# Loads, last scores and weight steps ahead of a first layer, rearranged

## The chip, the cores and the metric

One core of one Trainium2 chip. The metric is the device time of one execution in microseconds (us); the kernel before has a median of 1098.0 us over three runs (1097.93 to 1098.51).

## The reference

```python
# q, k, v: 6016 x 256
qn = q / (norm(q, axis=1) + 1e-6); kn = k / (norm(k, axis=1) + 1e-6)
a = softmax(kn.T @ qn / tau)                       # 256 x 256
x = v @ a
h = x @ w_in                                       # 6016 x 2048
g = where(h >= 1, h, where(h <= -1, 0, (h + 1) ** 2 / 4))
x = g @ w_out                                      # 6016 x 256
xn = x / sqrt(mean(x * x) + 1e-6) * rms_g
out = (silu(xn @ w_gate) * (xn @ w_val)) @ w_out2  # inner 1536
```

## The kernel before, in words

The 6016 rows of q and k are 47 blocks of 128. They are loaded in chunks of `RCH` blocks by SP; `qk_loaded[c]` counts both. TensorE multiplies each block's k, in two halves of 128 columns (`a` = 0, 1), by its q and sums into two banks. ScalarE squares each chunk, in two buffers, and VectorE adds the squares into `sumsq`; four small matmuls of it with ones are the norms. ScalarE's root, VectorE's reciprocal and a diagonal matrix give, by a matmul with ones, the row of inverse q norms (`QROW_BANK`). ScalarE scales the scores by the k norms (`scaled`), VectorE multiplies by the row, takes a maximum for each half, and ScalarE takes the exponential into `e_sb`. TensorE transposes `e_sb` (L1333), VectorE copies it to `eT_sb` (L974).

The attention is folded into the first layer: v @ a @ w_in is v @ (a @ w_in). `make_w1(p)` (L1194) makes a @ w_in for pair p of 128-column units, eight pairs in all, into banks 4 to 7; ScalarE copies it out with the softmax divisor (`w1_copy`, two copies a pair).

Both layers use Strassen's scheme with seven products for a 2 x 2 block product (`ORDER`: p1, p2, p7, p6, p4, p5, p3). So both operands need sums of blocks: `w1_sums` and `xc_sum`, four instructions each on VectorE. Each operand is then split into a rounded high part (`w1_high`, `xc_high`, `wo1_high` on ScalarE) and the rest (`w1_low`, `xc_low`, `wo1_low` on VectorE), and a product is three matmuls: high by high, rest by high, high by rest (L1224 to L1226). x is v in windows `T` of 1024 tokens. The first window is loaded as `v0_raw`, transposed by TensorE (L1308) and copied out by ScalarE; later ones come as `vstage` and are transposed by VectorE (`transpose_v`).

The first layer runs over `n1`, that is window T and pair p. Products whose bank is needed again are copied by ScalarE (`spare`: s1, s7, s2) and combined by VectorE (`combine`, L788). `relu`, `square` and `maximum` make g in two halves, `g_high` and `g_low` split it, and `piece1` (L1242 to L1244) multiplies it by w_out, one pair late, between the products of the next pair. Each engine works through an order written out by hand; semaphores alone tie them. In window 0 the orders also hold the weight steps of later pairs and, for window 1, the transposes and sums of v.

Ahead of the layer, TensorE's order is: scores, with the transposes of v behind chunk 7; the norms; two warming matmuls (`keep_warm`); the q row; six warming; the transposes; three warming; w1 of pairs 0, 1 and 2.

```python
            for n1 in range(N1):
                T, p = divmod(n1, PAIRS1)
                done = 0
                for name in ORDER:
                    if T == 0 and name == "p1":
                        pe.wait_ge(w1_split, p + 2 if p else 1)
                    if n1 == 0 and name == "p7":
                        pe.wait_ge(w1_split, 2)
```

## Time and profile before

| what | value |
|---|---|
| median of 3 runs | 1098.0 us |
| the profiled execution | 1098.53 us |
| its span, first to last instruction | 1096.7 us |
| TensorE matmul busy | 1086.5 us, 99% of the span |
| VectorE busy | 869.7 us, 79% |
| ScalarE busy | 800.6 us, 73% |
| mean granted TensorE clock | 1.000 |

Each kernel's page has the busy time of each engine, the chain that ended last, and the costliest groups. PE is TensorE's matmuls, PEld its weight loads, DVE VectorE, ACT ScalarE, SPq the queue of SP, which issues loads. A matmul with fp32 operands appears as two records. Durations of matmuls are modelled and overlap, so the distance of their starts counts. L numbers are lines of the kernel before.

### The profile page before, as it was taken

How to read it: one execution, taken by the hardware profiler on the slowest of the kernel's cores; microseconds unless marked ns; L12 is line 12 of the kernel's file. 1: busy time of each engine (PE TensorE's matmuls, PEld its weight loads, DVE VectorE, ACT ScalarE, POOL GpSimd, SP SyncE). 2: the span in 40 equal slices, each digit the busy share in tenths (PEclk: the TensorE clock that was granted, in tenths of full speed). 3: DMA queues.
4: the chain of work that ended last, by engine and by line, in shares of the span. 5: the costliest groups of instructions: out<-in, count | busy, mean ns of one | idle time of the engine just before them, and what ended most of it. 6: DMA issues, size and time to landing. Idle time of an engine off the chain costs nothing.

```text
span 1096.7 us, 14355 instructions
## 1 busy us (share of the span) xinstructions
PE 1086.5 (99%) x4970; PEld 908.5 (83%) x4970; DVE 869.7 (79%) x1271; ACT 800.6 (73%) x1149; POOL 2.3 (0%) x13
## 2 busy tenths in 40 slices
PE   8999999999999999999999999999999999999998
PEld 7877888888888888888888888888888888888998
DVE  5878888887887887889999888787877878777665
ACT  5678898898898898897887666567567556556554
POOL 0000000000000000000000000000000000000000
PEclk9999999999999999999999999999999999999999
DMA  9910112002002000003222010111111002011012
GB/s 341 315 25 1 22 37 58 1 20 58 1 20 53 1 20 20 1 30 106 58 92 58 1 39 20 20 37 39 37 20 39 11 10 53 1 20 20 1 20 54
DMA packets 109018, 48.77 MB, mean 44 GB/s; under 512 B 85266, under 2 KB 99218, under 8 KB 108946
## 3 DMA queue, kind: packets, MB, share of 16 engines
q1 hardware_dynamic: 108946, 47.86, 15.8%
q8 instruction: 39, 0.64, 0.2%
q14 instruction: 33, 0.27, 0.1%
HBM read 35.52 MB, written 12.32 MB: 44 GB/s over the span
## 4 chain that ended last, share of the span: by engine, by line
PE 95%; DVE 2%; ACT 1%; DMA 1%; issue 1%; SPq 0%; DVEq 0%; ACTq 0%
PE ps L1224 17%; PE ps L1226 17%; PE ps L1225 17%; PE ps L1242 8%; PE ps L1244 8%; PE ps L1243 8%; PE ps L1264 5%; PE ps L1263 5%; PE ps L1265 5%; PE ps L1299 3%; PE ps L1284 1%; PE ps L1288 1%; PE ps L1286 1%; PE ps L1194 1%; DMA qk_sb<-in_k_dram 1%
## 5 line engine op out<-in xcount | busy, mean ns | idle before, releaser
L430 ACT ACTIVATE s<-ps 128x512 f32<-128x512 f32 (+1 forms) x360 | 210.2, 588 | 35.5 <-PE ps L1226 21.5
L1224 PE MATMUL ps<-xc_hi,wc_hi 128*128 128x512 f32 (+1 forms) x504 | 195.6, 388 | 0.1
L1225 PE MATMUL ps<-xc_lo,wc_hi 128*128 128x512 f32 (+1 forms) x504 | 194.3, 386 | 0.0
L1226 PE MATMUL ps<-xc_hi,wc_lo 128*128 128x512 f32 (+1 forms) x504 | 194.3, 385 | 0.0
L1242 PE MATMUL ps<-g_hi,wo_hi 128*128 128x512 f32 (+1 forms) x384 | 150.2, 391 | 0.4 <-DVE g_lo L804 0.2
L430 ACT ACTIVATE h_hi<-cg 128x512 fp32r<-128x512 f32 (+1 forms) x144 | 88.3, 619 | 83.1 <-DVE cg L902 80.1
L1243 PE MATMUL ps<-g_lo,wo_hi 128*128 128x512 f32 (+1 forms) x384 | 148.1, 386 | 0.0
L1244 PE MATMUL ps<-g_hi,wo_lo 128*128 128x512 f32 (+1 forms) x384 | 148.0, 386 | 0.0
L788 DVE TENSOR_TENSOR h_sb<-ps,s 128x512 f32<-128x512 f32 (+1 forms) x144 | 97.8, 679 | 59.0 <-PE ps L1226 58.3
L804 DVE TENSOR_TENSOR g_lo<-h_sb,g_hi 128x1024 fp32r<-128x1024 f32 (+1 forms) x96 | 114.9, 1197 | 10.3 <-ACT g_hi L430 9.3
L882 DVE TENSOR_TENSOR h_lo<-cg,h_hi 128x512 fp32r<-128x512 f32 (+1 forms) x144 | 97.5, 677 | 30.1 <-ACT h_hi L430 26.4
L788 DVE TENSOR_TENSOR cv<-ps,s 128x512 f32<-128x512 f32 (+1 forms) x108 | 73.2, 678 | 58.3 <-PE ps L1226 52.0
L430 ACT ACTIVATE g_hi<-h_sb 128x1024 fp32r<-128x1024 f32 (+1 forms) x96 | 99.8, 1040 | 24.8 <-DVE h_sb L795 14.4
L1224 PE MATMUL ps<-xc_hi,w1c_hi 128*128 128x512 f32 (+1 forms) x288 | 112.3, 390 | 0.7 <-DVE h_sb L788 0.5
L1224 PEld LDWEIGHTS ps<-xc_hi,wc_hi 128*128 128x128 f32 x504 | 94.7, 188 | 20.9 <-ACT s L430 1.8
L1225 PE MATMUL ps<-xc_lo,w1c_hi 128*128 128x512 f32 (+1 forms) x288 | 111.2, 386 | 0.0
L1226 PE MATMUL ps<-xc_hi,w1c_lo 128*128 128x512 f32 (+1 forms) x288 | 111.2, 386 | 0.0
L1226 PEld LDWEIGHTS ps<-xc_hi,wc_lo 128*128 128x128 f32 x504 | 94.6, 188 | 17.9
L1225 PEld LDWEIGHTS ps<-xc_lo,wc_hi 128*128 128x128 f32 x504 | 94.7, 188 | 16.9
L485 ACT ACTIVATE q_sb<-q_sb 128x1024 f32<-128x1024 f32 (+1 forms) x96 | 99.8, 1039 | 1.5
L480 ACT ACTIVATE q_sb<-h_sb 128x1024 f32<-128x1024 f32 (+1 forms) x96 | 79.9, 832 | 22.6 <-DVE h_sb L788 22.2
L788 DVE TENSOR_TENSOR cg<-ps,s 128x512 f32<-128x512 f32 (+1 forms) x108 | 72.7, 677 | 27.7 <-PE ps L1226 26.1
(130 smaller groups left out, 1859.6 us busy)
## 6 DMA issues: line engine op xcount, KB each, us to landing
qk_sb<-in_q_dram SPq DMA_DIRECT2D x10, 512.0 KB, 10.2
qk_sb<-in_k_dram SPq DMA_DIRECT2D x10, 512.0 KB, 10.5
y_scratch<-y_sb SPq DMA_DIRECT2D x10, 512.0 KB, 3.0
xraw<-y_scratch SPq DMA_DIRECT2D x10, 512.0 KB, 4.3
out_dram<-outT_sb SPq DMA_DIRECT2D x80, 64.0 KB, 1.9
vstage<-in_v_dram SPq DMA_DIRECT2D x64, 64.0 KB, 2.4
wo_raw<-in_moe_w_out_dram SPq DMA_DIRECT2D x7, 512.0 KB, 9.5
w_in_raw<-in_moe_w_in_dram SPq DMA_DIRECT2D x4, 512.0 KB, 12.1
```

Of the source, the lines that this page charges most:

```text
L430: return nc.scalar.activation(dst, src, ACT.Copy, **kw)
L480: nc.scalar.activation(dst, src, ACT.Relu, bias=0.5, scale=0.5).then_inc(relu_ready, 1)
L485: nc.scalar.activation(q_sb[:, rows, 0:n], q_sb[:, rows, 0:n], ACT.Square).then_inc(square_ready, 1)
L788: nc.vector.tensor_tensor(dst, ps[:, bank, 0:n], spare[:, 0:n], ALU.add).then_inc(ready, 1)
L804: nc.vector.tensor_tensor(g_lo[:, rows, 0:n], h_sb[n1 % 2][:, rows, 0:n], g_hi[:, rows, 0:n].bitcast(F32), ALU.subtract).then_inc(g_lo_rea ...
L882: nc.vector.tensor_tensor(h_lo[:, f, cell], cg[:, f, cell], h_hi[:, f, cell].bitcast(F32), ALU.subtract).then_inc(h_lo_ready, 1)
L1224: nc.tensor.matmul(dst, w_h, x_h, start=p in ("p1", "p2", "p7"), stop=False, skip_group_check=True)
L1225: nc.tensor.matmul(dst, w_h, x_l, start=False, stop=False, skip_group_check=True)
L1226: nc.tensor.matmul(dst, w_l, x_h, start=False, stop=True, skip_group_check=True).then_inc(made[p], 1)
L1242: nc.tensor.matmul(dst, wo1_hi[:, u, cols], g_hi[:, qt, 0:n], start=start, stop=False)
L1243: nc.tensor.matmul(dst, wo1_hi[:, u, cols], g_lo[:, qt, 0:n], start=False, stop=False)
L1244: last = nc.tensor.matmul(dst, wo1_lo[:, u, cols], g_hi[:, qt, 0:n], start=False, stop=stop)
```

## The change

1. `RCH` becomes 1, 1, 2, 2, 2, 3, 3, seven fours, 2, 2, 1. ScalarE issues the k loads of chunks 0 to 2, first in its queue; SP issues all others. v is loaded behind the last k, and the first quarter of w_out ahead of the second half of w_in.
2. TensorE makes the scores of all but the last three chunks (five blocks), then the norms, the transposes of v, the last five blocks for half 0, the q row, the five blocks for half 1. The six warming matmuls go.
3. ScalarE copies the q row to memory, and VectorE scales scores by both norms in one instruction. Transpose, copy and w1 are made by halves: `make_w1_half(0, 0)` and `(1, 0)` need half 0 alone.
4. All `xc_sum`, `xc_high` and `xc_low` of window 0 move from under the scores to behind the norms; those of p5 and p3 on ScalarE and of p3 on VectorE into pair 0.
5. The w1 and wo1 steps are spread: in pair 0 ScalarE has all copies but that of pair 7, and the sums and splits stand in pairs 1 to 6. `piece1` of pair 0 waits for all w1 copies. On VectorE the steps in pairs 1 to 7, beside the sums and splits of x, are: pair 1 a transpose, `w1_low(2)`, `w1_sums(5)`; pair 2 a transpose, `w1_low(3)`, `wo1_low(1)`; pair 3 a transpose, `w1_low(4)`, `w1_low(5)`; pair 4 a transpose, `w1_sums(6)`, `wo1_low(2)`; pair 5 `wo1_low(3)`, `w1_low(6)`, `w1_sums(7)`, and the first sum of x; pair 6 `w1_low(7)`, two sums and a split of x; pair 7 a sum and three splits.

```diff
-    RCH = [1, 1, 2] + [RB] * ((NB - 5) // RB) + [2, 1]
+    RCH = [1, 1, 2, 2, 2, 3, 3] + [RB] * ((NB - 19) // RB) + [2, 2, 1]
     RAT = [sum(RCH[:i]) for i in range(len(RCH))]
     NC = len(RCH)
     FC = F1 // BANK
...
-                for i, src in enumerate((q_v, k_v)):
-                    sp.dma_start(qk_sb[:, i, RAT[c]:RAT[c] + nb, :],
-                                 src[:, RAT[c]:RAT[c] + nb, :]).then_inc(qk_loaded[c], 16)
-                if c == 4:
+                rows = slice(RAT[c], RAT[c] + nb)
...
+            sp.dma_start(v0_raw[:], v[0, 0:WIDE, :].rearrange("(b p) c -> p b c", p=P)).then_inc(v0_loaded, 16)
+
+            def load_wo1(i):
+                sp.dma_start(wo1_raw[:, 4 * i:4 * i + 4, :], wo1_v[:, 4 * i:4 * i + 4, :]).then_inc(wo1_loaded[i], 16)
+
             for c in range(FC):
+                if c == 2:
+                    load_wo1(0)
                 sp.dma_start(w_in_raw[:, :, c * BANK:(c + 1) * BANK],
                              w_in_v[:, :, c * BANK:(c + 1) * BANK]).then_inc(w_in_loaded[c], 16)
-            for i in range(4):
-                sp.dma_start(wo1_raw[:, 4 * i:4 * i + 4, :], wo1_v[:, 4 * i:4 * i + 4, :]).then_inc(wo1_loaded[i], 16)
-            sp.wait_ge(scored, NC)
+            for i in range(1, 4):
+                load_wo1(i)
+            sp.wait_ge(scored, CT)
             sp.wait_ge(squared, NC)
...
+            for c in range(3):
+                rows = slice(RAT[c], RAT[c] + RCH[c])
+                act.dma_start(qk_sb[:, 1, rows, :], k_v[:, rows, :]).then_inc(qk_loaded[c], 16)
...
-            act.wait_ge(scale_ready, 1)
-            act.wait_ge(scored, NC)
             for a in range(CT):
-                copy(scaled[:, a, :], ps[:, a, 0:C], scale=k_scale[:, a:a + 1]).then_inc(scaled_ready, 1)
+                act.wait_ge(v0_filled, a + 1)
+                copy(xraw[:, 2 * a:2 * a + 2, :],
+                     ps[:, V0_BANK + 2 * a:V0_BANK + 2 * a + 2, :]).then_inc(v0_copied, 1)
+            act.wait_ge(qrow_filled, 1)
+            copy(qrow[:], ps[:, QROW_BANK, 0:C]).then_inc(qrow_ready, 1)
+            xc_high(0, "p1")
+            xc_high(0, "p2")
...
             w1_copy(0)
+            xc_high(0, "p7")
             w1_high(0, 0)
+            xc_high(0, "p6")
+            w1_high(0, 1)
+            xc_high(0, "p4")
             w1_copy(1)
-            w1_high(0, 1)
-            w1_copy(2)
-            w1_high(1)
...
+                else:
+                    w1_copy(2)
+                    xc_high(0, "p5")
+                    w1_high(1)
                 spare(s7, "p7", c22_ready, n1, n, 3, s7_ready)
                 if n1 == 0:
+                    xc_high(0, "p3")
+                if T == 0 and p in (5, 6):
+                    w1_high(p + 1)
+                spare(s2, "p6", c21_ready, n1, n, n1 % 2, s2_ready)
+                if n1 == 0:
                     w1_copy(3)
-                spare(s2, "p6", c21_ready, n1, n, n1 % 2, s2_ready)
+                    w1_high(2)
+                if n1 == 2:
+                    w1_high(4)
+                if n1 == 3:
...
             last.then_inc(diag_ready, 1)
-            nc.vector.tensor_scalar(k_scale, inv_norms[:, CT:2 * CT], inv_tau, None, ALU.mult).then_inc(scale_ready, 1)
-            dve.wait_ge(qrow_filled, 1)
+            step(nc.vector.tensor_scalar(k_scale, inv_norms[:, CT:2 * CT], inv_tau, None, ALU.mult))
+            xc_sum(0, 0)
+            dve.wait_ge(qrow_ready, 1)
             for a in range(CT):
-                dve.wait_ge(scaled_ready, a + 1)
-                step(nc.vector.tensor_tensor(scores[:, a, :], ps[:, QROW_BANK, 0:C], scaled[:, a, :], ALU.mult))
+                dve.wait_ge(scored, a + 1)
+                step(nc.vector.scalar_tensor_tensor(scores[:, a, :], ps[:, a, 0:C], k_scale[:, a:a + 1], qrow[:],
+                                                    ALU.mult, ALU.mult))
+                if a == 1:
+                    copy_eT(0)
                 nc.vector.tensor_reduce(neg_max[:, a:a + 1], scores[:, a, :], axis=AX_X, op=ALU.max,
                                         negate=True).then_inc(max_ready, 1)
+                if a == 0:
+                    xc_low(0, "p1")
+            xc_sum(0, 1)
+            xc_sum(0, 2)
+            copy_eT(1)
             dve.wait_ge(exp_ready, CT)
             step(nc.vector.tensor_scalar(e_sum1, e_sum, 1e-9, None, ALU.add))
             nc.vector.reciprocal(inv_sum, e_sum1).then_inc(sum_ready, 1)
-            dve.wait_ge(eT_filled, 1)
-            nc.vector.tensor_copy(eT_sb[:], ps[:, ET_BANK, :].rearrange("p (a i) -> p a i", a=CT)).then_inc(eT_ready, 1)
-            for p in ORDER[5:7]:
-                xc_low(0, p)
+            xc_sum(0, 3)
+            xc_low(0, "p2")
             w1_sums(0)
             w1_low(0, 0)
             w1_low(0, 1)
+            xc_low(0, "p7")
             w1_sums(1)
-            w1_low(1)
-            wo1_low(0)
+            xc_low(0, "p6")
+            xc_low(0, "p4")
+            xc_low(0, "p5")
+            w1_sums(2)
 
...
+                else:
+                    w1_low(1)
                     w1_sums(3)
-                    w1_low(2)
-                    w1_low(3)
+                if n1 == 4:
+                    w1_sums(6)
+                if n1 == 5:
+                    w1_low(6)
...
+                    if p == 1:
+                        w1_low(2)
+                        w1_sums(5)
                     if p == 2:
+                        w1_low(3)
                         wo1_low(1)
                     if p == 3:
-                        w1_low(6)
-                        w1_low(7)
-                    if p in (4, 5):
-                        wo1_low(p - 2)
-                    if p in (4, 5):
-                        transpose_v(1, 2 * p - 7)
+                        w1_low(4)
+                        w1_low(5)
+                    if p == 4:
+                        wo1_low(2)
+                    if p == 5:
+                        w1_sums(7)
+                        xc_sum(1, 0)
                     if p == 6:
-                        for i in range(1, 4):
-                            xc_sum(1, i)
+                        xc_low(1, "p1")
...
                     nc.tensor.matmul(ps[:, 7, 0:P], ones[:], ones[:], start=True, stop=True)
 
+            def make_w1_half(p, a):
+                cols = slice(p * C, (p + 1) * C)
+                if p % 2 == 0 and a == 0:
+                    pe.wait_ge(w_in_loaded[p // 2], 16)
+                if p == 0:
+                    pe.wait_ge(eT_ready, a + 1)
...
                 if T == 0 and i == 0 and p % 2 == 0:
                     pe.wait_ge(wo1_split, p // 2 + 1)
...
+            for a in range(CT):
+                for b in range(2 * NCH):
+                    bank = V0_BANK + 2 * a + b // NCH
+                    last = nc.tensor.transpose(ps[:, bank, (b % NCH) * P:(b % NCH + 1) * P],
+                                               v0_raw[:, b, a * P:(a + 1) * P], ident[:])
+                last.then_inc(v0_filled, 1)
+            for c in range(LATE, NC):
+                pe.wait_ge(qk_loaded[c], 32)
+            for b in range(RAT[LATE], NB):
+                last = score(b, 0)
+            last.then_inc(scored, 1)
             pe.wait_ge(diag_ready, 1)
             for a in range(CT):
                 last = nc.tensor.matmul(ps[:, QROW_BANK, a * P:(a + 1) * P], ones[:], diag[:, a, :], start=True,
                                         stop=True)
             last.then_inc(qrow_filled, 1)
-            keep_warm(6)
-            for a in range(CT):
-                pe.wait_ge(exp_ready, a + 1)
-                for b in range(CT):
-                    last = nc.tensor.transpose(ps[:, ET_BANK, b * C + a * P:b * C + (a + 1) * P],
-                                               e_sb[:, a, b * P:(b + 1) * P], ident[:])
-            last.then_inc(eT_filled, 1)
+            for b in range(RAT[LATE], NB):
+                last = score(b, 1)
+            last.then_inc(scored, 1)
+            pe.wait_ge(v0_copied, 2)
+            keep_warm(2)
+            transpose_e(0)
             keep_warm(3)
-            pe.wait_ge(eT_ready, 1)
-            make_w1(0)
-            make_w1(1)
+            make_w1_half(0, 0)
+            transpose_e(1)
+            make_w1_half(1, 0)
+            make_w1_half(0, 1)
+            make_w1_half(1, 1)
             make_w1(2)
 
             for n1 in range(N1):
```

TensorE, from the norms to the softmax; `ones` against itself is warming, `sumsq` the norms, `ident` a transpose, `diag` the q row. Before:

```order
L1299 MATMUL ps<-qk_sb_54 128x256 [waits qk_loaded14]
L1299 MATMUL ps<-qk_sb_54 128x256
L1318 MATMUL ps<-ones_50,sumsq_57 128x1 [waits added]
L1318 MATMUL ps<-ones_50,sumsq_57 128x1 x3
L1185 MATMUL ps<-ones_50 128x128 [waits v0_copied]
L1185 MATMUL ps<-ones_50 128x128
L1326 MATMUL ps<-diag_58,ones_50 128x128 [waits diag_ready]
L1326 MATMUL ps<-diag_58,ones_50 128x128
L1185 MATMUL ps<-ones_50 128x128 x6
L1333 MATMUL ps<-ident_49,e_sb_61 128x128 [waits exp_ready]
L1333 MATMUL ps<-ident_49,e_sb_61 128x128
L1333 MATMUL ps<-ident_49,e_sb_61 128x128 [waits exp_ready]
```

Now:

```order
L1375 MATMUL ps<-ones_50,sumsq_57 128x1 [waits added]
L1375 MATMUL ps<-ones_50,sumsq_57 128x1 x3
L1384 MATMUL ps<-ident_49,v0_raw_56 128x128 [waits const_ready,v0_loaded]
L1384 MATMUL ps<-ident_49,v0_raw_56 128x128 x15
L1360 MATMUL ps<-qk_sb_54 128x256 [waits qk_loaded16,qk_loaded15,qk_loaded14]
L1360 MATMUL ps<-qk_sb_54 128x256 x4
L1394 MATMUL ps<-diag_58,ones_50 128x128 [waits diag_ready]
L1394 MATMUL ps<-diag_58,ones_50 128x128
L1360 MATMUL ps<-qk_sb_54 128x256 x5
L1233 MATMUL ps<-ones_50 128x128 [waits v0_copied]
L1233 MATMUL ps<-ones_50 128x128
L1257 MATMUL ps<-ident_49,e_sb_61 128x128 [waits exp_ready]
```

The wait for `added` stands ahead of ten score matmuls, five on either side of the q row.

VectorE, from the factor for the k norms (`small` at L963; behind it now at L986) to the weights' sums. Before:

```order
L963 TENSOR_SCALAR small<-small 128x2
L967 TENSOR_TENSOR scores<-ps,scaled 128x256 [waits scaled_ready,qrow_filled]
L968 TENSOR_REDUCE small<-scores 128x1 [waits chain]
L967 TENSOR_TENSOR scores<-ps,scaled 128x256 [waits scaled_ready]
L968 TENSOR_REDUCE small<-scores 128x1 [waits chain]
L971 TENSOR_SCALAR small<-small 128x2 [waits exp_ready]
L972 RECIPROCAL small<-small 128x2 [waits chain]
L974 COPY eT_sb<-ps 128x512 [waits eT_filled]
L782 TENSOR_TENSOR xc_lo<-xraw,xc_hi 128x512 [waits xc_hi_ready] x2
L737 TENSOR_TENSOR w1c_raw_80<-w1c_raw_80 128x128 [waits w1_copied]
```

Now:

```order
L800 TENSOR_TENSOR xraw<-xraw 128x512 [waits v0_copied,chain]
L991 SCALAR_TENSOR_TENSOR scores<-ps,small,qrow 128x256 [waits scored,qrow_ready]
L995 TENSOR_REDUCE small<-scores 128x1 [waits chain]
L806 TENSOR_TENSOR xc_lo<-xraw,xc_hi 128x512 [waits xc_hi_ready]
L991 SCALAR_TENSOR_TENSOR scores<-ps,small,qrow 128x256 [waits scored]
L950 COPY eT_sb<-ps 128x2x128 [waits eT_filled,chain]
L995 TENSOR_REDUCE small<-scores 128x1
L800 TENSOR_TENSOR xraw<-xraw 128x512 [waits xsum_ready,v0_copied] x2
L950 COPY eT_sb<-ps 128x2x128 [waits eT_filled]
L1003 TENSOR_SCALAR small<-small 128x2 [waits exp_ready]
L1004 RECIPROCAL small<-small 128x2 [waits chain]
L800 TENSOR_TENSOR xraw<-xraw 128x512 [waits xsum_ready,v0_copied]
```

Steps of x (`xraw`, `xc_lo`) stand between those of the softmax, and the copy of half 0 stands ahead of the maximum of half 1.

ScalarE, from the table load to the weights' splits. Before:

```order
L430 ACTIVATE scaled<-ps,small 128x256 [waits scored,scale_ready]
L430 ACTIVATE scaled<-ps,small 128x256
L578 ACTIVATE e_sb,small<-scores,small 128x256 [waits max_ready] x2
L430 ACTIVATE wo_hi<-wo_raw 128x1024 [waits wo1_loaded0]
L430 ACTIVATE w1c_raw_80<-ps,small 128x2x128 [waits w1_filled,sum_ready]
L430 ACTIVATE w1c_raw_80<-ps,small 128x2x128
L430 ACTIVATE w1c_hi_64<-w1c_raw_80 128x256 [waits w1_copied]
L430 ACTIVATE w1c_raw_81<-ps,small 128x2x128 [waits w1_filled]
L430 ACTIVATE w1c_raw_81<-ps,small 128x2x128
L430 ACTIVATE w1c_hi_64<-w1c_raw_80 128x640 [waits w1sum_ready]
```

Now:

```order
L436 ACTIVATE xraw<-ps 128x1024 [waits v0_filled] x2
L436 ACTIVATE qrow<-ps 128x256 [waits qrow_filled]
L436 ACTIVATE xc_hi<-xraw 128x512 [waits v0_copied] x2
L586 ACTIVATE e_sb,small<-scores,small 128x256 [waits max_ready] x2
L436 ACTIVATE wo_hi<-wo_raw 128x1024 [waits wo1_loaded0]
L436 ACTIVATE w1c_raw_80<-ps,small 128x2x128 [waits w1_filled,sum_ready]
L436 ACTIVATE w1c_raw_80<-ps,small 128x2x128
L436 ACTIVATE xc_hi<-xraw 128x512 [waits xsum_ready]
L436 ACTIVATE w1c_hi_64<-w1c_raw_80 128x256 [waits w1_copied]
L436 ACTIVATE xc_hi<-xraw 128x512 [waits xsum_ready]
L436 ACTIVATE w1c_hi_64<-w1c_raw_80 128x640 [waits w1sum_ready]
L436 ACTIVATE xc_hi<-xraw 128x512 [waits xsum_ready]
```

Two copies of v and two splits of x stand ahead of the exponentials, and splits of x between the weight steps.

## Rows read from the trace of the kernel before

**Rows 1.** The page, chain that ended last, share of the span by engine.
```profile
PE 95%; DVE 2%; ACT 1%; DMA 1%; issue 1%; SPq 0%; DVEq 0%; ACTq 0%
```
**Rows 2.** Windows of the whole run: start:end, length, busy us (x instructions) by engine.
```profile
0.00:10.53 10.53, 7.16 (x28) 5.92 (x29) 3.52 (x4) 3.82 (x6) 2.26 (x13) 1.00 0.79 259
...
27.90:50.20 22.30, 22.30 (x114) 19.62 (x112) 20.59 (x23) 15.44 (x16) 0.00 (x0) 1.00 1.00 361
50.20:56.70 6.50, 4.91 (x37) 4.10 (x37) 4.04 (x15) 4.54 (x10) 0.00 (x0) 1.00 0.63 100
...
62.20:80.10 17.90, 16.95 (x74) 13.20 (x73) 14.19 (x31) 14.72 (x26) 0.00 (x0) 1.00 0.00 0
80.10:104.70 24.60, 24.56 (x106) 19.56 (x107) 22.12 (x32) 21.41 (x29) 0.00 (x0) 1.00 0.00 1
...
129.00:1000.00 871.00, 870.80 (x3857) 720.24 (x3857) 709.01 (x1026) 654.32 (x937) 0.00 (x0) 1.00 0.13 32
```
**Rows 3.** Timeline, 0 to 28 us: start us, us, engine, line, what (idle before).
```profile
0.74 0.39 SPq L351 DMA_DIRECT2D qk_sb<-in_q_dram  x1
...
3.71 2.44 PE L1299 MATMUL ps<-qk_sb 128*128 128x256 f32 x8
...
6.71 1.99 PE L1299 MATMUL ps<-qk_sb 128*128 128x256 f32 x8 [0.56 <-DMA qk_sb<-in_k_dram]
...
10.53 17.53 PE L1299 MATMUL ps<-qk_sb 128*128 128x256 f32 x80 [1.82 <-DMA qk_sb<-in_k_dram]
```
**Rows 4.** Chain that ended last, 28 to 62 us: start us, us, what.
```profile
28.07 1.75 PE ps L1308 x16
...
50.17 0.80 PE ps L1318 x8
...
56.73 5.45 PE ps L1194 x24
```
**Rows 5.** DMA view, first line after the slices: windows 0 to 6 and 0 to 38 us.
```profile
DMA packets 867, 1.09 MB, mean 182 GB/s; under 512 B 91, under 2 KB 603, under 8 KB 867
...
DMA packets 5710, 13.59 MB, mean 358 GB/s; under 512 B 763, under 2 KB 2525, under 8 KB 5709
```
**Rows 6.** Timeline of ScalarE and VectorE under the scores.
```profile
15.95 1.92 ACT L559 ACTIVATE squares<-qk_sb 128x2048 f32<-128x2048 f32 x1 [0.72 <-DMA qk_sb<-in_k_dram]
...
17.90 5.11 DVE L932 TENSOR_TENSOR sumsq<-sumsq,squares 128x1024 f32<-128x1024 f32 x4 [0.15 <-ACT squares L559]
...
48.65 0.69 DVE L944 TENSOR_TENSOR sumsq<-sumsq,squares 128x512 f32<-128x512 f32 x1
```
**Rows 7.** Groups by line and shape, 0 to 62 us: count | busy us, mean ns | idle before.
```profile
L782 DVE TENSOR_TENSOR xc_lo<-xraw,xc_hi 128x512 fp32r<-128x512 f32 x7 | 4.5, 685 | 0.0
...
L430 ACT ACTIVATE xc_hi<-xraw 128x512 fp32r<-128x512 f32 x7 | 4.0, 620 | 1.1 <-DVE xraw L776 1.1
```
**Rows 8.** Timeline, pair 0 and the start of pair 1.
```profile
58.82 0.84 ACT L430 ACTIVATE w1c_raw<-ps,small 128x256 f32<-128x256 f32 x2 [2.42 <-PE ps L1194]
...
75.79 0.47 PE L1224 MATMUL ps<-xc_hi,w1c_hi 128*128 128x512 f32 x1 [0.50 <-DVE h_sb L788]
...
80.08 0.50 PE L1242 MATMUL ps<-g_hi,wo_hi 128*128 128x512 f32 x1 [0.23 <-DVE g_lo L804]
```
**Rows 9.** Timeline of VectorE, pair 2.
```profile
90.56 0.68 DVE L788 TENSOR_TENSOR h_sb<-ps,s 128x512 f32<-128x512 f32 x1
...
93.57 1.23 DVE L804 TENSOR_TENSOR g_lo<-h_sb,g_hi 128x1024 fp32r<-128x1024 f32 x1 [0.42 <-ACT g_hi L430]
95.18 0.69 DVE L788 TENSOR_TENSOR h_sb<-ps,s 128x512 f32<-128x512 f32 x1 [0.39 <-PE ps L1226]
...
96.92 1.09 DVE L753 TENSOR_TENSOR w1c_lo<-w1c_raw,w1c_hi 128x896 fp32r<-128x896 f32 x1
97.92 1.22 DVE L733 TENSOR_TENSOR wo_lo<-wo_raw,wo_hi 128x1024 fp32r<-128x1024 f32 x1
...
100.28 0.69 DVE L788 TENSOR_TENSOR h_sb<-ps,s 128x512 f32<-128x512 f32 x1
```

151 lines of the change are left out of this document (78 added, 73 removed).

## The prediction

> **What bounds the kernel now.** I read first the shares of the chain that ended last: TensorE holds 95% of the span and every other engine 2% or less [rows 1]. Then the busy time by stretch [rows 2]: from 129 to 1000 us TensorE is busy 870.80 of 871.00 us, so all that lies behind the first window of tokens only starts earlier or later with what is ahead of it. From 62.20 to 80.10 us it is busy 16.95 of 17.90 us. The two stretches with holes are the first 10.53 us (7.16 busy, and 12 of those records are warming matmuls) and 50.20 to 56.70 us (4.91 busy, most of it warming). The change is ahead of the first layer, so I count in one coin: TensorE's time. It can win only holes and warming matmuls there, and lose only by new holes.
>
> The instructions in order of time show the first hole [rows 3]. The first score chunk starts at 3.71 us, eight records take 2.44 us, then come waits of 0.56 and 1.82 us for k; from 10.53 us on 80 records take 17.53 us, 0.219 us each, without a hole. A block of 128 rows is four records, 0.874 us. The chain [rows 4] shows the second: scores end at 50.17 us, the first w1 matmul starts at 56.73 us, and the 6.56 us between hold norms (0.80 us), a table load on ScalarE, and the softmax row on ScalarE and VectorE in turn.
>
> **Term 1, the start of the scores.** SP needs 0.39 to 0.43 us for each load, two for each chunk; the first one begins at 0.74 us [rows 3]. Now ScalarE issues k of chunks 0 to 2, so the first four blocks are issued by about 2.1 us and not 3.5, and the next chunks hold 2, 2, 3, 3 blocks and not 4, 4. ScalarE pays three issues, some 1.3 us by SP's rows (no row shows its own), ahead of its table load; its first square waits for the first load anyway: hidden. But bytes bound this too: 1.09 MB moved in the first 6 us [rows 5], and the first stretch has 259 GB/s at a DMA share of 0.79 where the third has 361 at 1.00 [rows 2]. I walk the landings, as estimates: the third chunk, with it four blocks or 1.05 MB, released TensorE at 6.71 us [rows 3] when about 1.3 MB had moved. With 0.15 MB more under way early, landings are some 3.1, 4.25, 6.1, 7.65, 9.3, 11.7, 13.8 and 16.8 us. TensorE then computes 3.15 to 4.0, 4.3 to 5.2, 6.15 to 11.4, and 11.75 to 17.0 us for block 14. Before, block 14 ended at 10.53 + 10 x 0.874 = 19.27 us. The gain is 2.3 us; with landings in strict order of bytes the same walk gives 3.0. I take 2.6, between the two. The ends: all holes gone is 0.56 + 1.82 + 0.7 (2.44 less eight records) + 0.5 = 3.6; only SP's issue time, with landings held by bytes, 1.0. The Trainium skill, DMA: Bandwidth & Descriptors (Rules for kernel authors), says that loads spread over issuing engines run on the same 16 DMA engines and that only issue time is saved, which is usually small beside the transfer. By it term 1 would be its low end, 1.0; the share of 0.79 agrees with it only in part, since a fifth of the engines' time is still free there.
>
> **Term 2, from the last score to the w1 weights.** TensorE now does 42 blocks, the norms, the 16 transposes of v (1.75 us [rows 4], before in the middle of the scores: no change in its sum), the last five blocks for the first half of the rows (2.19 us), the q row, the same blocks for the second half (2.19 us). It reaches the norms at 50.17 - 2.6 - 1.75 - 4.37 = 41.45 us. Is the sum of squares there? VectorE adds eight blocks in 5.11 us [rows 6], 0.64 a block; bytes come at about 0.655 us a block. 13.59 MB had moved by 38 us [rows 5]; without v in front, 1.05 MB or 2.6 us, and with the better start, the last q and k land near 34.7 us. The chunk that ScalarE takes up at 15.95 us was added by 20.45 [rows 6]; with a pipeline of some 5 us behind the last landing the sum ends near 39.8 us. In the old order it ended at 49.34 us [rows 6], 0.8 us ahead of the norms; 1.6 us of margin is left, so no wait.
>
> Norms end at 42.25, the diagonal is ready 2.0 us after their start by the old rows, 43.45 us, and TensorE needs it at 46.2: hidden behind v and the first half. So is the table load. The q row ends at 46.65, the second half at 48.85 us. Meanwhile ScalarE copies v (2 us from 43.9), the q row (0.45) and splits p1 and p2 of x (0.62 each [rows 7]) until 48.55; VectorE scores half 0, takes its maximum, splits p1. The exponential of half 0 runs 48.55 to 49.25, its transpose and copy until 50.2, the first w1 half starts at 50.35 us. Half 1 is scored at 49.5, its maximum comes behind the copy at 50.65, exponential to 51.4, transpose, two subtractions of x and the copy until 52.5. TensorE fills with the half-made w1 of pairs 0 and 1, short of work for some 0.8 us, and has made three pairs at 56.2 us. Before: 56.73 + 5.45 = 62.18 us. From norms to there: 14.75 us, of which 1.75 + 4.37 + 5.45 = 11.57 is work that was done before too, so 3.18 us are left where 50.17 to 56.73 had 6.56. The gain is **3.4 us**. Ends: 1.9, when the chain of half 1, with x's steps queued between its own on VectorE, comes 1.5 us later; 4.2, with no hole in the half-made w1.
>
> **Term 3, pair 0.** The x splits (seven of 0.685 us on VectorE, seven of 0.62 us on ScalarE [rows 7]) and four subtractions, once under the scores, now stand between the weight steps. Queued ahead of the copy of p7's product on ScalarE are two w1 copies (0.84 each [rows 8]), p5's split and w1's split; I get that copy at 61.9 us and TensorE asking at 60.9: a new hole of 1.0. Gone are the hole of 0.5 at 75.79 us and some of those ahead of 80.08 us [rows 8], since the splits of pairs 2 and 3 no longer stand ahead of the third combination. From the third w1 to the fourth product of pair 1 the old trace takes 18.9 us for 76 records (17.3 us), 1.6 lost; my walk has 1.5 lost. **Gain 0.1**, ends -2.0 and +1.3.
>
> **Term 4, pairs 1 to 7.** VectorE gets 3.3 us more in them: one `w1_sums` (four short subtractions, about 1.1) and two `w1_low` (1.09 each [rows 9]) that were in pair 0. One pair is 45 records or 10.24 us on TensorE. In pair 2 the combinations at 90.56 and 100.28 us are 9.72 us apart with two splits between them and 0.81 us idle [rows 9]. Records overlap by some 0.08 us, so a pair without extras costs 6.8 us, and pairs 1 to 4 with 2.9 to 3.1 us come to 9.8; pair 5 with 4.26 to about 10.9. What pair 5 has too much, 0.7 us, fits into the 0.5 to 1 us by which, in my walk, a pair's splits are early. So I take **0**; ends -2.5 (idle time as in rows 9 stays in each pair) and +0.3. The loads behind q and k are 5.2 MB, 13 us at 0.4 MB a microsecond: the last lands near 48 us and the first use of w_in is at 50.35: nothing.
>
> **Sum.** 2.6 + 3.4 + 0.1 + 0 = 6.1 us. The profiled execution took 1098.53 us with a span of 1096.7, 0.5 above the median of 1098.0; against the median I forecast **1091.9 us**, and a span of 1090.6.
>
> **Rivals.**
> (a) Bytes hold the start. For it: the first stretch moves 259 GB/s with a share of 0.79, so small pieces are slow themselves, and TensorE wants 0.262 MB each 0.874 us, 300 GB/s. Against it: the four-block chunks that made TensorE wait to 10.53 us are split. Term 1 is 1.0: 1.0 + 3.4 + 0.1 = 4.5, 1093.5 us. Chance 0.17. This is what the Trainium skill's rule of Term 1 amounts to.
> (b) New holes behind the scores: the x steps in the queues of ScalarE and VectorE delay half 1 and pair 0. For it: no row shows them there, and both queues are in order. Against it: the walk fits them into waits for TensorE. Terms 2 and 3 at 1.9 and -1.4: 2.6 + 1.9 - 1.4 = 3.1, 1094.9 us. Chance 0.13.
> (c) More is won, no hole in pair 0 and all landings in time: 3.2 + 3.8 + 0.8 + 0.2 = 8.0, 1090.0 us. Chance 0.10.
> (d) Slower: VectorE sets the pace of pairs 1 to 7. It is filled 22.12 of 24.60 us from 80.10 us on already [rows 2], and 3.2 us of extras a pair follow. Above 10.24 us a pair every microsecond is TensorE's too; 6.1 us are eaten at 11.1 us a pair, and slower by over 0.2% starts at 11.45. With 11.5, that is no overlap of records (10.2), the 0.8 idle and half a microsecond of new waits, 7 x 1.26 = 8.8 are lost: 1100.7 us. Against it: the 9.72 us measured with 2.3 of extras. Chance 0.03.
> (e) The sum of squares is late. It decides from 41.45 us on, and each microsecond costs one; at 43 us the result is 1093.5 us. The margin speaks against it. Chance 0.05.
> (f) The moved parts give nothing, each hole reappears in the next wait: 1098 us. Chance 0.02.
> The forecast has the remaining 0.50. Two runs of this kernel are told from each other at about 0.2%, 2.2 us. So faster by over that 0.95, within it 0.02, slower 0.03. The range of 1090.0 to 1095.0 leaves out (d), (f), and the outer parts of (b), (c) and the ends.
>
> **What would show it.** First score record near 3.2 us, 14 blocks done near 17 us, norms near 41.5 us with no wait for the sum, granted clock 1.00 in all stretches, no hole between the norms and the end of the scores, first w1 record near 50.4 us, first product of pair 0 near 56.3, first matmul of layer one's second product near 73.7 us where it was 80.08, and a distance of 10.24 us from pair to pair. A wait of TensorE for the added squares, one for ScalarE's copies over 1.5 us, or combinations more than 10.3 us apart in pairs 1 to 7 would prove the step with that name wrong.

## The result and the profile after

The changed kernel takes 1095.48 us (median of 13 runs, 1094.63 to 1095.83), the kernel before 1098.17 us in the same series (13 runs). The ratio is 0.9973, 95% interval 0.9964 to 0.9981: faster by 2.7 us, where 6.1 were forecast. The profiled execution has a span of 1093.7 us where before had 1096.7. The time is 0.5 us outside the range, on the side of too little gain.

First the busy time of the changed kernel by stretch (columns as in [rows 2]):

```profile
0.00:10.53 10.53, 7.49 (x32) 6.54 (x33) 3.78 (x5) 5.09 (x7) 2.26 (x13) 1.00 0.80 270
43.20:62.00 18.80, 18.68 (x104) 16.03 (x105) 12.97 (x33) 13.76 (x28) 0.00 (x0) 1.00 0.67 158
62.20:80.10 17.90, 17.80 (x80) 14.62 (x79) 15.59 (x29) 16.86 (x28) 0.00 (x0) 1.00 0.00 1
129.00:1000.00 871.00, 868.95 (x3847) 717.98 (x3846) 706.38 (x1021) 651.37 (x936) 0.00 (x0) 1.00 0.12 31
```

Three things against [rows 2]. The first 10.53 us hold 7.49 us of matmuls where they held 7.16, or 32 records for 28: one block of 128 rows more, which is 0.87 us of work. From 62.20 to 80.10 us the holes are gone, 17.80 for 16.95. But from 129 to 1000 us TensorE is busy 868.95 us and not 870.80: there is a hole of 1.85 us that was not there, in the stretch that the prediction had called full. Pair 7 of the first window lies in it. The granted clock is 1.00 throughout.

The timeline of the changed kernel, 0 to 9 us (start us, us, engine, line, what, idle before), is to be read against [rows 3]:

```profile
0.73 1.38 ACTq L564 DMA_DIRECT2D qk_sb<-in_k_dram  x3
0.74 1.82 SPq L351 DMA_DIRECT2D qk_sb<-in_q_dram  x4
...
3.73 2.10 PE L1360 MATMUL ps<-qk_sb 128*128 128x256 f32 x8
...
7.88 1.35 PE L1360 MATMUL ps<-qk_sb 128*128 128x256 f32 x5 [2.05 <-DMA qk_sb<-in_k_dram]
```

All k of the first four blocks is asked for by 2.1 us, as the change intends, and yet the first scores start where they started (3.71 before), and blocks 3 and 4, the third chunk, come at 7.88, later than before's 6.71. What is won is that no wait of 1.82 us for four blocks follows. The DMA view of the first 9 us has the loads (count, KB each, median us from issue to landing), and below them the same load of the kernel before:

```profile
qk_sb<-in_k_dram ACTq DMA_DIRECT2D x2, 128.0 KB, 2.7
...
qk_sb<-in_k_dram ACTq DMA_DIRECT2D x1, 256.0 KB, 6.2
```

```profile
qk_sb<-in_k_dram SPq DMA_DIRECT2D x1, 256.0 KB, 3.6
```

The load that TensorE waits for, ScalarE's third, took 6.2 us from issue to landing; SyncE's took 3.6 before. It was not a lack of bytes. What had moved by 6.71 us, first in the kernel before and then in the changed one, and in the changed one by 7.86 us, when the third chunk was there:

```profile
DMA packets 935, 1.34 MB, mean 200 GB/s; under 512 B 96, under 2 KB 608, under 8 KB 935
...
DMA packets 1019, 1.35 MB, mean 201 GB/s; under 512 B 105, under 2 KB 617, under 8 KB 1019
...
DMA packets 1262, 1.79 MB, mean 228 GB/s; under 512 B 132, under 2 KB 644, under 8 KB 1262
```

The chain that ended last in the changed kernel, 43 to 58 us (start us, us, what), answers to [rows 4]:

```profile
43.18 0.79 PE ps L1375 x8
43.97 1.81 PE ps L1384 x16
45.77 2.16 PE ps L1360 x10
47.94 0.44 PE ps L1394 x4
48.38 2.16 PE ps L1360 x10
...
51.88 1.10 PE ps L1242 x4
...
57.79 0.50 PE ps L1286
58.29 0.24 PE ps L1287
```

Norms (L1375), transposes of v, the last five blocks for half 0, q row, half 1, warming matmuls, the first w1 half at 51.88, the first product of pair 0 at 57.79 us. A product behind a wait, as here, is shown with a longer first matmul (0.50 us) than one in a stream, so the lead is read from its second matmul, L1287. In the chain of the kernel before that is L1225:

```profile
62.41 0.23 PE ps L1225
```

The difference is 4.12 us.

Then pair 7. First the kernel before, TensorE's first products of pair 7 and of the next two pairs, in its timeline:

```profile
139.25 0.39 PE L1224 MATMUL ps<-xc_hi,w1c_hi 128*128 128x512 f32 x1
...
149.66 0.39 PE L1224 MATMUL ps<-xs_hi,w1c_hi 128*128 128x512 f32 x1
...
160.01 0.39 PE L1224 MATMUL ps<-xs_hi,w1c_hi 128*128 128x512 f32 x1
```

The same products of the changed kernel, with its two stalls between them:

```profile
133.63 0.39 PE L1286 MATMUL ps<-xc_hi,w1c_hi 128*128 128x512 f32 x1
...
135.44 0.39 PE L1288 MATMUL ps<-xc_hi,w1c_lo 128*128 128x512 f32 x1
135.96 0.50 PE L1286 MATMUL ps<-xc_hi,w1c_hi 128*128 128x512 f32 x1
...
142.67 0.50 PE L1306 MATMUL ps<-g_hi,wo_hi 128*128 128x512 f32 x1 [1.60 <-DVE g_lo L828]
...
146.23 0.39 PE L1286 MATMUL ps<-xs_hi,w1c_hi 128*128 128x512 f32 x1
...
156.59 0.39 PE L1286 MATMUL ps<-xs_hi,w1c_hi 128*128 128x512 f32 x1
```

The lead over before is 5.62 us at the start of pair 7 and 3.43 at the next pair: 12.60 us where before took 10.41. ScalarE and VectorE of the changed kernel in that place show who waits for whom:

```profile
138.46 0.69 DVE L812 TENSOR_TENSOR h_sb<-ps,s 128x512 f32<-128x512 f32 x1 [0.28 <-PE ps L1288]
139.07 0.68 DVE L800 TENSOR_TENSOR xraw<-xraw 128x512 f32<-128x512 f32 x1
139.78 0.63 ACT L436 ACTIVATE xc_hi<-xraw 128x512 fp32r<-128x512 f32 x1 [1.95 <-DVE xraw L800]
140.32 1.04 ACT L436 ACTIVATE g_hi<-h_sb 128x1024 fp32r<-128x1024 f32 x1
141.39 1.23 DVE L828 TENSOR_TENSOR g_lo<-h_sb,g_hi 128x1024 fp32r<-128x1024 f32 x1 [1.65 <-ACT g_hi L436]
```

VectorE makes the fourth sum of x for the next window (L800, `xc_sum(1, 3)`) behind the second combination of the pair (L812), which waits for a product. ScalarE has `xc_high(1, "p7")` at the head of its queue, waits 1.95 us for that sum, and behind it stands g's second split, whose input had been ready. VectorE's `g_lo` waits 1.65 us for the split, and TensorE 1.60 us for `g_lo`. The sum needed nothing of the combination; only the order put it there.

The lead over before, by matching matmuls: 0.87 us at the norms (before's 50.17 less the 1.75 and 4.37 us of work that now stands behind them is 44.05, now 43.18), 4.12 at the first product, 5.78 at the fourth product of pair 1 (81.05 and 75.27 us in the chains that ended last), 5.62 at pair 7, 3.43 behind it, 3.0 at the end.

### The profile page after: what moved, and what is told of

The parts are those of the page before. It is cut to its first block, busy times and chain, and to the rows that moved or that the text cites. A ratio compares the mean times of both kernels' runs of the same rounds, so it can differ in the third digit from the quotient of the medians.

```text
span 1093.7 us, 14343 instructions
## 1 busy us (share of the span) xinstructions
PE 1084.4 (99%) x4958; PEld 906.5 (83%) x4958; DVE 869.7 (80%) x1273; ACT 799.7 (73%) x1150; POOL 2.3 (0%) x13
## 4 chain that ended last, share of the span: by engine, by line
PE 96%; DVE 2%; DMA 1%; ACT 1%; issue 1%; ACTq 0%; DVEq 0%
PE ps L1286 17%; PE ps L1288 17%; PE ps L1287 17%; PE ps L1306 8%; PE ps L1307 7%; PE ps L1308 7%; PE ps L1327 5%; PE ps L1328 5%; PE ps L1329 5%; PE ps L1360 4%; PE ps L1242 1%; PE ps L1348 1%; PE ps L1352 1%; PE ps L1350 1%; DMA qk_sb<-in_k_dram 1%
## 5 line engine op out<-in xcount | busy, mean ns | idle before, releaser
L1287 PE MATMUL ps<-xc_lo,wc_hi 128*128 128x512 f32 (+1 forms) x504 | 194.3, 385 | 0.0
L812 DVE TENSOR_TENSOR h_sb<-ps,s 128x512 f32<-128x512 f32 (+1 forms) x144 | 97.8, 680 | 60.1 <-PE ps L1288 59.6
L812 DVE TENSOR_TENSOR cv<-ps,s 128x512 f32<-128x512 f32 (+1 forms) x108 | 73.1, 678 | 58.5 <-PE ps L1288 52.3
L1287 PE MATMUL ps<-xc_lo,w1c_hi 128*128 128x512 f32 (+1 forms) x288 | 111.1, 386 | 0.0
L1287 PEld LDWEIGHTS ps<-xc_lo,wc_hi 128*128 128x128 f32 x504 | 94.7, 188 | 16.8
L812 DVE TENSOR_TENSOR cg<-ps,s 128x512 f32<-128x512 f32 (+1 forms) x108 | 72.8, 678 | 27.5 <-PE ps L1288 25.5
```

What stands on the lines that cost most here:

```text
L812: nc.vector.tensor_tensor(dst, ps[:, bank, 0:n], spare[:, 0:n], ALU.add).then_inc(ready, 1)
L1287: nc.tensor.matmul(dst, w_h, x_l, start=False, stop=False, skip_group_check=True)
```

## The experiments

Each is the changed kernel with the edit shown. "Norms" is the start of the eight norm matmuls in the chain, the same code in all of them. In the six profiles with the changed start and full clock it lay between 42.39 and 43.43 us, so one profile tells a difference of 1 us there, not one of 0.5. "The length of pair 7" is the distance from its first product to the first of the next pair: 10.41 us before, 12.60 in the changed kernel.

**1. SyncE issues all loads.**

```diff
-            for c in range(3):
-                act.dma_start(qk_sb[:, 1, rows, :], k_v[:, rows, :]).then_inc(qk_loaded[c], 16)
...
-                if c >= 3:
+                if c >= 0:
```

> The changed kernel with one part undone: SP issues the three early k loads again, each behind its q. Theory A (ScalarE's k of chunk 2 took 6.2 us to land, because what SP had issued meanwhile shares the DMA engines with it): chunk 2 lands near 6.5 us and not 7.86, TensorE's norms start 0.8 to 1.4 us earlier than 43.18, total 1094.3. Rival B (small pieces are slow whoever issues them): chunk 2 lands at 7.9 us again, total 1095.5. Rival C (ScalarE's issue did help, only less): first chunks land later, total 1096.3.

Measured: 1095.34 us (before 1099.03 in this series), ratio 0.9963, interval 0.9949 to 0.9977, span 1093.6. Norms at 42.82. Its timeline at the start:

```profile
3.71 2.53 PE L1357 MATMUL ps<-qk_sb 128*128 128x256 f32 x8
6.90 1.99 PE L1357 MATMUL ps<-qk_sb 128*128 128x256 f32 x8 [0.66 <-DMA qk_sb<-in_k_dram]
9.24 11.92 PE L1357 MATMUL ps<-qk_sb 128*128 128x256 f32 x54 [0.35 <-DMA qk_sb<-in_k_dram]
```

In this profile one queue brings blocks 3 and 4 one microsecond earlier than two did (6.90 for 7.88), and waits 0.35 us later on; at the norms it comes out even. The same start once more, in experiment 13, has blocks 3 and 4 at 7.51 us and the norms at 42.82 again. So theory A's landing was nearly met here and its gain was not: ScalarE's issue is worth nothing that can be told.

**2. ScalarE issues k of seven chunks.**

```diff
-            for c in range(3):
+            for c in range(7):
...
-                if c >= 3:
+                if c >= 7:
```

> ScalarE issues k of the first seven chunks, SP their q. Theory A (the two queues share the engines, so a lone k load behind a longer stream of the other queue is late, and equal streams are not): each chunk's q and k land together, chunk 2 near 6.2 us, norms 1.2 to 2 us earlier than 43.18, total 1094.0, unless ScalarE's later table load (near 3.9 us) makes the sum of squares late. Rival B (small pieces): chunk 2 near 7.9 us, total 1095.5.

Measured: 1095.72 us, ratio 0.9966 (0.9953 to 0.9979). Blocks 3 and 4 at 8.06 us, norms at 43.37. ScalarE's first square starts at 5.87 us, behind 3.70 us of issues and the table load, and is still not waited for. More of ScalarE's issue brings nothing either. Theory A, that two equal streams land together near 6.2 us, fails in landing and in time: streams of unequal length are not what made the third chunk late.

**3. The fourth sum of x one place earlier on VectorE.**

```diff
+                if n1 == 7:
+                    xc_sum(1, 3)
...
-                if n1 == 7:
-                    xc_sum(1, 3)
```

(above the second combination, not below it)

> In pair 7 VectorE makes window 1's fourth x sum ahead of the second combination and not behind it. Theory A (ScalarE's split of p7 for window 1 waits for this sum and holds g's split behind it, TensorE waits 1.6 us at 142.67): the sum is 0.6 to 0.7 us earlier, the wait falls to about 1.0, total 1094.8. Rival B (VectorE has too much to do in pairs 5 to 7, so order does not matter): wait still 1.6, total 1095.5.

Measured: 1094.18 us, ratio 0.9951 (0.9936 to 0.9966), span 1092.1, 1.6 below the changed kernel's. Half of these 1.6 us are the start, since the norms stand at 42.39 us in this profile and at 43.18 in the other; pair 7 takes 11.62 us, 0.98 less. The wait for `g_lo` in pair 7 is 0.60 us:

```profile
140.80 0.50 PE L1306 MATMUL ps<-g_hi,wo_hi 128*128 128x512 f32 x1 [0.60 <-DVE g_lo L828]
```

**4. g's split ahead of x's split on ScalarE.**

```diff
-                if into:
+                if into and T:
                     xc_high(T + 1, "p7")
...
                 if n1:
                     g_high(n1 - 1, 1)
+                if into and not T:
+                    xc_high(T + 1, "p7")
```

> ScalarE splits p7 for window 1 behind g's second split in pair 7, VectorE unchanged. Theory A (a wait at the head of ScalarE's queue): the 1.6 us wait of TensorE goes, lead over the kernel before stays near 5.3 us, total 1093.7 to 1093.9. Rival B (VectorE overfull): wait stays above 1 us, total 1095.3.

Measured: 1094.06 us, ratio 0.9948 (0.9933 to 0.9963), span 1092.0. ScalarE in pair 7:

```profile
137.79 1.06 ACT L436 ACTIVATE g_hi<-h_sb 128x1024 fp32r<-128x1024 f32 x1 [0.39 <-DVE h_sb L821]
139.37 0.63 ACT L436 ACTIVATE xc_hi<-xraw 128x512 fp32r<-128x512 f32 x1 [0.52 <-DVE xraw L802]
```

The split of g now runs at 137.79 us and not 140.32, and the longest wait of TensorE for `g_lo` is 0.2 us. Norms at 42.84; pair 7 takes 10.87 us, 1.73 less. Two edits on two engines, each moving one instruction, take the same wait away, the first by 1.0 of 1.6 us, the second all of it. No work was removed, so what held TensorE was an order, not VectorE's load.

**5. The old chunks, issued by SyncE.**

```diff
-    RCH = [1, 1, 2, 2, 2, 3, 3] + [RB] * ((NB - 19) // RB) + [2, 2, 1]
+    RCH = [1, 1, 2] + [RB] * 9 + [2, 2, 2, 1]
```

with the edit of experiment 1.

> The changed kernel with the old start: SP issues all k loads, chunks 1, 1, 2, then nine of 4, then 2, 2, 2, 1, so that the last three chunks still hold five blocks. Theory A (what the start won came from the smaller chunks, not from ScalarE's issue: with SP alone and small chunks four blocks were done at 9.24 us, in the kernel before at 10.53): four blocks done near 10.5 us, norms near 44.1 us, total 1096.6. Rival B (ScalarE's issue carries the gain): this kernel and the run with SP issue and small chunks are equal, norms near 42.8 us, total 1095.3.

Measured: 1096.05 us (before 1098.76 in this series), ratio 0.9973 (0.9962 to 0.9984). Norms at 44.00: 1.2 us later than in experiment 1, as theory A had it, and no earlier than the 44.05 worked out above for the kernel before.

```profile
7.81 1.99 PE L1357 MATMUL ps<-qk_sb 128*128 128x256 f32 x8 [0.64 <-DMA qk_sb<-in_k_dram]
10.62 10.63 PE L1357 MATMUL ps<-qk_sb 128*128 128x256 f32 x48 [0.82 <-DMA qk_sb<-in_k_dram]
```

TensorE again gets its first four-block chunk only past 10.5 us, as in [rows 3]. The smaller chunks are what the start gained.

**6. Both halves' last scores ahead of the q row.**

```diff
             last.then_inc(scored, 1)
+            for b in range(RAT[LATE], NB):
+                last = score(b, 1)
+            last.then_inc(scored, 1)
             pe.wait_ge(diag_ready, 1)
...
             last.then_inc(qrow_filled, 1)
-            for b in range(RAT[LATE], NB):
-                last = score(b, 1)
-            last.then_inc(scored, 1)
```

> The last five blocks' scores of both halves stand ahead of the q row. Theory A (half by half hides the q row, its copy and half 0's softmax under half 1's scores): the first w1 matmul comes about 2 us later behind the norms than the 8.7 us of the changed kernel, total 1097.2. Rival B (ScalarE's copies of v and its two splits are what half 0 waits for, so the order matters little): 0.5 us later, total 1095.9.

Measured: 1097.87 us, ratio 0.9990 (0.9981 to 1.0000), 2.4 us above the changed kernel. The chain behind the q row:

```profile
52.24 0.46 PE ps L1397 x4
...
52.73 0.38 ACT qrow L436
53.11 1.04 ACT xc_hi L436 x2
54.15 0.58 ACT e_sb L586 x2
...
55.88 1.71 PE ps L1242 x4
```

and its stretch from 45.30 to 62.00 us:

```profile
45.30:62.00 16.70, 15.06 (x83) 13.15 (x82) 7.95 (x21) 8.31 (x17) 0.00 (x0) 0.90 0.62 134
```

ScalarE's copy of the q row, its two splits of x and the exponential stand on the path with nothing of TensorE's beside them; TensorE waits 1.6 us for `e_sb`. From norms to first product it takes 17.98 us, the changed kernel 14.61. Part of that is the clock: the granted clock of the stretch is 0.90, a mean of time at 2.4 and at 1.2 GHz, and the first four w1 records take 1.71 us where they take 1.10 in the changed kernel, the next eight 2.61 for 1.80. That is 1.4 us; 2.0 are left for the order. The profile is of the slowest of ten executions, 1101.07 us and 3.2 above their median, so its size is that of one execution; the medians are 2.4 apart. Its granted clock is 0.90 in the first 10.53 us, and its norms stand at 45.33 us; then it is 1.00 from 20 to 56 us and 0.56 from 56 to 58, behind 4 us in which TensorE was busy for 2.36. As the clock was low at the start too, that it is the hole that lowers it is not shown.

**7. No warming matmuls around the first transposes.**

```diff
             pe.wait_ge(v0_copied, 2)
-            keep_warm(2)
             transpose_e(0)
-            keep_warm(3)
```

> The five warming matmuls around the first transpose are gone. Theory A (the first two, 0.44 us, stand on the chain between exponential and transpose, the other three fill a wait): first w1 matmul 0.3 us earlier, clock 1.00, total 1095.1. Rival B (without them TensorE's clock falls): a granted clock under 1.00 after 50 us and 3 us more.

Measured: 1095.54 us (median of six, see below), ratio 0.9961 (0.9949 to 0.9974), clock 1.00. Norms at 43.43, first product at 57.82, 14.39 us apart. In this profile they cost nothing and protect nothing: TensorE waits 0.7 us for `eT_sb` in their place. But one of the six executions took 1855.71 us, with a granted clock of 0.603; the other five took 1094.73 to 1095.63, and of the 165 executions whose clock is on record no other is under 0.997. There is no trace of it, so whether it has to do with the missing matmuls is open, and rival B is not excluded.

**8. The splits of w1 for pairs 2 and 3 back in pair 0.**

```diff
                     w1_low(1)
                     w1_sums(3)
+                    w1_low(2)
+                    w1_low(3)
...
                     if p == 1:
-                        w1_low(2)
                         w1_sums(5)
                     if p == 2:
-                        w1_low(3)
                         wo1_low(1)
...
-                if n1 == 1:
-                    w1_high(3)
...
                 if n1 == 0:
                     w1_copy(5)
+                    w1_high(3)
```

> The splits of w1 for pairs 2 and 3 are back in pair 0, as before the change. Theory A (term 3: spreading the steps took the hole at the last product of pair 0 and those in pair 1 away, 1.4 us in all): from the first product of pair 0 to the fourth of pair 1 the kernel takes 1 to 1.5 us more than 17.5 us, of which pairs 1 and 2 give nothing back, total 1096.7. Rival B (these splits fit into VectorE's waits in pair 0): the same 17.5 us, total 1095.5.

Measured: 1097.56 us, ratio 0.9988 (0.9979 to 0.9997), 2.1 above the changed kernel. Two waits of TensorE that the changed kernel does not have:

```profile
71.82 0.50 PE L1285 MATMUL ps<-xc_hi,w1c_hi 128*128 128x512 f32 x1 [0.46 <-DVE xc_lo L805]
...
75.75 0.50 PE L1285 MATMUL ps<-xc_hi,w1c_hi 128*128 128x512 f32 x1 [0.87 <-ACT s L436]
```

By the starts of the matmuls, first product to fourth product of pair 1 takes 19.27 us, with the change 17.32, before 19.05. Spreading these three steps is worth 2 us in pair 0 and 1, and nothing of it is given back in pairs 1 to 6.

**9. One-block chunks, issued by SyncE** (`RCH = [1] * 6 + [2, 2] + [RB] * 8 + [2, 2, 1]` and the edit of experiment 1).

> SyncE issues all loads, and q and k begin with six one-block chunks, then 2, 2 and eight of 4 blocks, then 2, 2, 1 (the changed kernel has 1, 1, 2, 2, 2, 3, 3 and seven of 4). Theory, the start goes by the size of the chunks TensorE waits for: with SyncE as the issuer the change from the old chunks to the new ones gave 44.00 - 42.82 = 1.2 us at the norms; one-block chunks take a first part of what is left, so no single wait of TensorE over 0.5 us before the first four-block chunk, norms near 42.3 us, 1094.8 us. Rival, the bytes that have landed hold the start whatever the chunks: the waits are spread over more chunks with the same sum, norms at 42.6 to 43.2 us, 1095.3 us. Third: eight issues of 0.4 us for four blocks hold the start (0.8 us a block against 0.87 that TensorE needs), and the jump from two blocks to four brings back a wait near 1 us there: norms at 43.5 us or later, 1096 us.

Measured: 1096.86 us (before 1098.24), ratio 0.9985 (0.9976 to 0.9994). Norms at 44.44. The third expectation holds in its time, only partly in its place:

```profile
8.32 1.13 PE L1357 MATMUL ps<-qk_sb 128*128 128x256 f32 x4 [0.23 <-DMA qk_sb<-in_k_dram]
...
11.57 3.94 PE L1357 MATMUL ps<-qk_sb 128*128 128x256 f32 x16 [0.72 <-DMA qk_sb<-in_k_dram]
16.04 5.23 PE L1357 MATMUL ps<-qk_sb 128*128 128x256 f32 x23 [0.53 <-DMA qk_sb<-in_k_dram]
```

Small waits at each block, and one of 0.72 and one of 0.53 us further on. It moved 207 GB/s in the first 10.53 us, where experiment 1 moved 238 and the changed kernel 270.

**10. One-block chunks, k of the first eight from ScalarE.**

> The one-block chunks (six of 1, two of 2, eight of 4) with k of the first eight chunks issued by ScalarE and q by SyncE. With SyncE alone they had the norms at 44.44 and 44.13 us in two runs, where the changed chunks have 42.8 with SyncE alone. Theory, bytes and their grain hold the start, not issue time: norms stay at 43.8 us or later, 1096.5 us. Rival, 0.8 us of issue for each block was what held the one-block run: with two issuers norms go to 42.8 us or earlier, 1095.2 us.

Measured: 1094.65 us (4 runs, 1094.26 to 1096.07; before 1098.97), ratio 0.9957 (0.9940 to 0.9973). Norms at 43.70; 276 GB/s in the first 10.53 us. The theory fails: by the median the rival holds, 1094.65 us against its 1095.2, and the interval of the ratio lies wholly below that of experiment 9, 0.9976 to 0.9994. So with one issuer the issue time was most of what one-block chunks cost. The norms say less, some 0.6 us of 1.5 given back, which is inside what one profile can tell; and this profile is of the slowest of the four executions, 1096.07 us. The version is not told apart from experiment 1 (0.9949 to 0.9977), whose chunks are larger and whose loads all come from SyncE, though its 276 GB/s are more than any other version moved. It has to wait too:

```profile
8.72 12.46 PE L1360 MATMUL ps<-qk_sb 128*128 128x256 f32 x54 [0.92 <-DMA qk_sb<-in_k_dram]
```

**11. The old chunks, k of the first three from ScalarE**: the issue part of the change alone (only `RCH` as in experiment 5).

> The changed kernel with the old chunks (1, 1, 2, nine of 4, 2, 2, 2, 1), k of the first three issued by ScalarE as in the change: the part of the change at the start that is issue alone. With SyncE as issuer of all, norms stood at 44.00 us and the run took 1096.05 us. Theory: nothing, norms at 43.8 to 44.3 us, since the next chunk of four blocks (1 MB) holds TensorE by its bytes, 1096.1 us. Rival: the issue part was worth 0.5 us or more of what the prediction gave to the start, norms at 43.4 us or earlier, 1095.5 us.

Measured: 1095.83 us, ratio 0.9972 (0.9962 to 0.9981); experiment 5 has 0.9973. Norms at 44.06 against 44.00.

```profile
8.11 1.99 PE L1360 MATMUL ps<-qk_sb 128*128 128x256 f32 x8 [2.10 <-DMA qk_sb<-in_q_dram]
10.68 10.63 PE L1360 MATMUL ps<-qk_sb 128*128 128x256 f32 x48 [0.57 <-DMA qk_sb<-in_k_dram]
```

The early issue alone is worth nothing: the first of the two waits grows as the second shrinks.

**12. Both edits of pair 7 together** (experiments 3 and 4).

> The start as changed; in pair 7 VectorE sums the fourth group of x ahead of the third combination, and ScalarE splits the sum of p7 behind g's second half, so both edits that gave 1.3 to 1.4 us alone. Theory, both take away the same wait (of 1.6 us, plus 0.6 at the next two products): together little more than each alone, 1093.9 us, the wait for g_lo in pair 7 0.0 to 0.2 us. Rival, they are two waits: 1093.0 us. Third, on ScalarE g's half moved forward delays the split for the next window: a new wait at window 1's first products, 1094.5 us.

Measured: 1093.76 us (before 1098.24), ratio 0.9954 (0.9942 to 0.9967), span 1091.2. Pair 7 takes 10.71 us, where the two edits alone had 11.62 and 10.87: little more than each alone, and one wait, as the theory has it. TensorE is busy 870.55 of the 871.00 us behind 129 us again, before's 870.80 [rows 2] but for 0.25.

**13. The same with SyncE's issues.**

> As the run before with both waits taken away, and with all loads of k issued by SyncE. Theory: ScalarE's issues bring nothing (-0.3 to +0.3 us), 1093.6 us, and the two edits add up as they lie 90 us apart. Rival: ScalarE's issues are worth something once nothing behind eats it: 1094.5 us or more, slower than the run with ScalarE's issues by over 0.5.

Measured: 1093.39 us, ratio 0.9952 (0.9939 to 0.9964), span 1091.6. The fastest median here, not told apart from experiment 12. It is 2.1 us below the changed kernel by span and by median (of two series), and the two intervals against before, 0.9939 to 0.9964 and 0.9964 to 0.9981, only touch. TensorE is busy 870.61 of the 871.00 us behind 129 us.

**14. The same with one-block chunks.**

> SyncE's issues, one-block chunks, both waits of pair 7 taken away. Theory: the sum of the parts, what the one-block chunks give with SyncE's issues (0.5 us, if they do) on top of the version without them: 1093.1 us. Rival, the one-block chunks give nothing: the same time as that version, 1093.6 us, or 1 us later by the wait at the first four-block chunk.

Measured: 1094.45 us, ratio 0.9965 (0.9952 to 0.9977). Norms at 44.13, the wait at `g_lo` gone. One microsecond later than experiment 13, as the second alternative had it; experiment 9's loss repeats.

## Why the prediction was wrong

The sum had four terms, in us; measured are differences of the two profiled executions.

| term | predicted | ends | measured | shown by |
|---|---|---|---|---|
| 1, start of the scores | 2.6 | 1.0 to 3.6 | 0.9 | 1, 2, 5, 11 |
| 2, last score to w1 | 3.4 | 1.9 to 4.2 | 3.2 | 6 |
| 3, pair 0 | 0.1 | -2.0 to 1.3 | 1.7 | 8 |
| 4, pairs 1 to 7 | 0 | -2.5 to 0.3 | -2.4 | 3, 4, 12 |
| behind pair 7 | 0 | none given | -0.4 | not seen again in 12 |
| sum | 6.1 | | 3.0 | |

**Term 1 is the first step that failed.** The walk of the landings took it that four k loads issued 1.4 us earlier put 0.15 MB more under way and that all later landings move forward with it, the third chunk to 6.1 us. It landed at 7.86 us. By 6.71 us the changed kernel had moved 1.35 MB and the kernel before 1.34, so the early issues had brought no more bytes by then. And when the third chunk was there 1.79 MB had moved, of which its four blocks are 1.05, so some 0.74 MB was not for them; at the same point before it was 0.29. The prediction counted bytes in order of use, and they did not arrive in it. What the walk should have given is its own rival (a), which held the start at 1.0.

What made the third chunk late is not shown. In the nine profiles in which ScalarE issues k of the first three chunks, or of more, and these three are 1, 1 and 2 blocks, ScalarE takes up the third chunk between 7.06 and 8.32 us; in the four in which SyncE issues all, before among them, between 6.69 and 7.79. Two queues were later on the whole, but the ranges overlap. Of the seven profiles with the changed start, four have ScalarE's third load at 6.2 to 6.6 us and three at 3.8 to 4.4, and in these three it is q that lands last.

The Trainium skill, DMA: Bandwidth & Descriptors (Rules for kernel authors, and Issuing engines are not separate DMA queues), which stood beside it, says that spreading issues over engines saves issue time alone, usually little beside the transfer: experiments 1, 5 and 11 agree (norms 42.82 with one issuer against 43.18, and 44.00 against 44.06). Only where each load was one block, 0.8 us of issues for 0.87 us of scores, did a second issuer bring something, 2.2 us by the medians of two series and 0.4 to 0.7 us at the norms (44.44 and 44.13 to 43.70). The whole 1 us that the start gained is due to the smaller chunks: 42.82 against 44.00 with one issuer, 43.18 against 44.06 with two, where the kernel before stands at 44.05.

**Term 2 was right**, in its size and in its place: 3.25 us. The sum of squares was ready at 40.95 us, before the norms at 43.18, and the diagonal was in time. That is 1.1 us later than the walk's 39.8: at the forecast's own 41.45 us the margin would have been 0.5 and not 1.6, so rival (e) was nearer than it looked, and the late start hid it. Experiment 6 shows that the half-by-half scores carry some 2.0 us of the term by the chain of one execution.

**Term 3 was too low.** From the first product on it gained 1.7 us; counted as the prediction did, from the end of the third w1 (62.18 us before, 57.68 now), it gained 1.3, its high end, and 3.6 fall to term 2. The predicted new hole of 1.0 us ahead of p7's copy came to 0.25 us (the product behind it starts at 62.64 us, 0.48 us behind the matmul before it where 0.23 is the rule), and from 62.20 to 80.10 us TensorE lacks 0.10 us. ScalarE's copy of p7's product did run at 61.90 us, as walked, but the work ahead of it began 1.5 us later than walked, at 51.88 us and not 50.35, and so did TensorE's: the queue took 10.0 us where the walk had 11.5. The walk laid ScalarE's steps end to end by their durations from [rows 7, 8], but starts of ScalarE's instructions lie closer than their durations (splits of 0.62 us begin 0.52 us apart in the changed kernel). That this overlap makes the whole difference was not tried. Experiment 8 shows what the spread is worth, 2 us, more than the old trace's 1.6 us of loss, since with the x steps in pair 0 the unspread order would have been worse than before.

**Term 4 is the second step that failed.** It was a budget of VectorE's time for each pair, and as a budget it was right: pairs 2 to 4 take 31.07 us from first product to first product (82.10 to 113.17), in the kernel before too (87.78 to 118.85). It did not look at who waits for what in pair 7, where the change put the fourth sum of x behind a combination, with a waiting split of ScalarE, and g's split, behind it. The low end of -2.5 covers it by size, by another mechanism. The prediction also took the stretch from 129 us on as beyond the change, because it was full before; but pair 7, whose order the change edits, runs there from 139.25 to 149.66 us. What was needed stood in the list of the change, which says that pair 7 now holds a sum: in the order before all four sums stand ahead of pair 7's first combination. Experiments 3 and 4 give 1.3 to 1.4 us of medians back, and 0.98 and 1.73 us of pair 7's length. A rest stays in pair 7: in experiment 12 it takes 10.71 us, before's 10.41. TensorE starts a product 0.3 us late there (135.96 us above), with ScalarE's copy of p1's product behind g's split and a split of x; that this is the cause was not tried.

The 0.4 us lost behind pair 7 are the size of what one profile differs from another: in experiment 12 the lead is 5.42 us behind pair 7 (160.01 less 154.59) and 5.5 at the end.

**The rivals.** (a) was right on the size of the start, but not in its sum, 1093.5, since the loss of pair 7 came on top. (b) gave 1094.9, nearest to the result, by the wrong place: nothing was lost behind the scores. (d), a loss in pairs 1 to 7, was right on the place and wrong on the mechanism and the size. The forecast with terms 1 and 4 as measured, 0.9 + 3.4 + 0.1 - 2.4 = 2.0, would have been 1.0 too low: pair 0 gave 1.6 us more than forecast, and term 2 and what lies behind pair 7 took 0.6 back.

The range was too narrow for another reason than its parts: the ends of terms 1 and 4, 1.0 and -2.5, were both in the text, and both came, for reasons that have nothing to do with each other. They give 2.0 us, or 1096.0, outside 1095.0.

## What to carry to other kernels

When TensorE waits for loads at the start, cut the chunks that it waits for, down to the point where a chunk's issue costs what its computation does; a second issuing engine was no gain until then, and the chunk that was waited for came no earlier with it. When a step is moved in an engine's queue, budgets per stretch are not enough: for each moved step, write down what it waits for, what stands behind it, and who waits for that, up to the last stretch, where the other buffers' work begins. Where two unknowns can both be bad, add their bad ends before drawing the range.

## What the runs showed of the hardware

- Landing time was not a matter of size alone: a 256 KB load of k took 3.6 us in the kernel before, 5.2 (median) with all loads on SyncE's queue and smaller chunks, and from ScalarE beside SyncE's stream 6.2, or anything from 3.8 to 6.6 in seven profiles of the same start.
- Asking earlier did not move more: 1.35 MB by 6.71 us with k of three chunks issued from ScalarE's queue, 1.34 without.
- A higher rate is not an earlier start: 276 GB/s in the first 10.53 us went with norms at 43.70 us, and 238 GB/s with 42.82.
- Issuing a load took ScalarE 0.46 us (1.38 for three; 3.70 for seven is 0.53 each); a single one of SyncE's 0.39 to 0.79.
- The same code reached the norms anywhere between 42.39 and 43.43 us in six profiles at full clock, and at 45.33 in a seventh with a granted clock of 0.90 in the first 10.53 us.
- One execution of 165 with the clock on record ran at a granted clock of 0.603 and took 1855.71 us where its five siblings took 1095; why is not known.
